# Three expert tiles ahead of the last routing step, and one score matmul fewer for each slot, in an attention, mixture-of-experts and Mish kernel

## The chip, the cores and the metric

The kernel is one program on one core of a Trainium2 chip. The core has TensorE (matmuls, called PE in the profile, with its weight loads as PEld), VectorE (DVE), ScalarE (ACT) and GpSimd (POOL), and SyncE (SP), which here only issues DMAs. ScalarE and GpSimd can issue DMAs too. The metric is the device time of one execution in microseconds (us), taken as the median of several runs.

## The reference

Three stages run one after the other on 4 batches of 576 tokens with 8 heads of 64:

```python
scores = q @ k.T / sqrt(64)                    # per batch and head, 576 x 576
scores = where(scores >= rowmax - tau, scores, -1e9)
attn = softmax(scores); x = attn @ v            # to (2304, 512)

logits = x @ w_gate + modality_bias[modality_id]     # 8 experts
e = argmax(logits); gate = softmax(logits)[e]
out[e rows] = gate * (relu(x @ w1[e]) @ w2[e])       # 512 -> 1024 -> 512

h = out @ w_in                                   # 512 -> 2048
y = (h * tanh(softplus(h))) @ w_out              # 2048 -> 512
```

All data is float32. With these inputs only two experts get tokens: 16 tiles of 128 rows for the first and 3 for the second.

## The kernel before

**Attention** (`attention_phase`) runs over 80 slots, `NS`. A slot is 128 query rows (64 in every fifth slot) of one pair of heads; five slots make a pair, four pairs a batch (20 slots, `PER`). The slots are software-pipelined: in step c of the loop TensorE does the scores of slot c (`scores`), attn times v of slot c-3 (`pv`), the transposes of slot c-2 (`turn`) and the per-head rows of slot c-3 (`rows_out`, which also multiplies by the gate weights). VectorE scales the scores into SBUF and finds the row's extreme (`copy_scores`, L519), and masks (`probs`, L532). ScalarE does the exponentials (L433) and copies the transposed probabilities out of PSUM (`evacuate`, L442). GpSimd adds the threshold (`find_limit`, L254). Head a of the pair lies on partitions 0 to 63 and head b on 64 to 127, so a full slot's scores are four float32 products of 288 columns, two for each head; for head b the first of them is made of two matmuls, of 64 and 224 columns, since b's keys are stored in another order in the probabilities than in k (L325, L326). The 64-row slot takes its two heads in two matmuls of the full 128 partitions (L332, L333).

**Routing.** When a batch's 20 slots are done, VectorE spreads its routing over the next slots, one small step each: `choose` (best expert), `ranks` on TensorE (each token's rank in its expert, by triangular matmuls L405 and L407), `place` and `fill_rows`; then GpSimd scatters the batch's rows to the DRAM tensor `xs`, grouped by expert (L272, five indirect DMAs, one per slot). A row of `xs` has 576 values: for each head 64 of x and 8 of the gate product; into two of these the gate value and the row number are written. For the last batch nothing is left to overlap with, and these steps stand in a row. Then ScalarE writes eight blocks of 128 zero rows behind the last row of each expert (L476) and VectorE computes the tables of tiles and experts. From batch 0 the kernel already knows one used expert (`find_lead`); GpSimd loads its w1 and w2 in attention and splits w1 into a high and a low part there (L286, L288).

**Experts** (`expert_phase`). An outer loop runs over the used experts (a rank), an inner one over its tiles. For each tile TensorE transposes x (`turn_x`, L833), multiplies by w1 in two halves (L845 to L847: high by high, high by low, low by high), transposes the hidden values (`turn_h`, L856) and multiplies by w2 (L869 to L871). SP issues, for tile i+2, the load of x, 64 of every 72 values of a row (L798), and of the two values gate and row number (L802), and then the store of the finished tile. At the start of a rank SP loads the next expert's `wa` and `wb`, 2 MB each, and ScalarE and VectorE split w2 (L921, L959); at its end they split the next w1 (L933, L968). GpSimd meanwhile loads and splits `w_in` for the last stage (L774 to L784).

**Mish stage** (`mish_phase`): six chunks of 384 rows; its first rows are loaded from ScalarE (`load_y`, L1059).

The functions that the diff touches, with the line numbers of the profile:

Of the kernel before, what the change touches and what calls it, by code (L numbers as in the profile page):

```python
# [46 lines left out]
VBD, VREST, VCOLS = 2 * QT * D, 2 * QT * D + P, 2 * QT * D + 2 * P  # L47
ROUTE, RANK = PER + 3, 7
LOAD_AT, SPLIT_AT = ROUTE + RANK + 10, ROUTE + PER - 1
ALL_CONSTS = 18  # L50
GATE_COL, ID_COL = D, D + 1
# [6 lines left out]
MAXT = LAST + 2  # L58
# [29 lines left out]
def attention_phase(nc, t, io):  # L88
# [4 lines left out]
    scattered = t["scattered"]  # L93
    sb, sem = placer(nc, t["arena"]), t["sem"]

# [29 lines left out]
    lead_key = sb("lead_key", [1, 2, E])  # L125
    before = sb("before", [1, E, E])
# [15 lines left out]
    last = sb("last", [1, 1])  # L142
    tcl = sb("tcl", [1, MAXT])
    tcl128 = sb("tcl128", [1, MAXT])
    x = sb("x", [P, 2, TT, XW])
    qk = sb("qk", [P, 2, 2 * S + P])
# [4 lines left out]
    otsb = sb("otsb", [P, 2, P])  # L151

# [30 lines left out]
    ends_known = sem("ends_known")  # L183

# [13 lines left out]
    def sync(sp):  # L198
# [8 lines left out]
        for n in range(2, PAIRS):  # L207
            u = n % 2
            sp.wait_ge(scores_done, TT * (n - 1))
            sp.dma_start(qk[:, u], io["qk"][n]).then_inc(qk_in[u], 16)  # L210
            sp.wait_ge(pv_done, TT * (n - 1))
            sp.dma_start(vsb[:, u], io["v"][n]).then_inc(v_in[u], 16)

    def gpsimd(pool):
# [3 lines left out]
        pool.memset(t["ysb"][:, YRING - 1, DM:], 0.0).then_inc(consts, 1)  # L218
# [21 lines left out]
        for h in range(2):  # L240
            rows = slice(h * D, h * D + D)
            if h:
                pool.wait_ge(wx_done, 2 * HP)
            for i in range(HP):
                pool.tensor_copy(wx[rows, i, h, 0:D], ident[rows, rows]).then_inc(wx_done, 1)
                pool.tensor_copy(wx[rows, i, h, D:HW], wg[rows, i, :]).then_inc(wx_done, 1)
# [18 lines left out]
        def scatter(b, tt):  # L265

            if tt == 0:
                pool.wait_ge(slot_done, b + 1)
                pool.wait_ge(rows_full, b + 1)
            rows = P if tt < QT else REM  # L270
# [10 lines left out]
        def split_lead(piece):  # L281

            cols = slice(piece * 512, piece * 512 + 512)
            if piece == 0:
                pool.wait_ge(w1_in, 16)
            pool.tensor_copy(w1_hi[:, cols], w_raw[:, cols]).then_inc(split_own, 1)  # L286
            pool.wait_ge(split_own, piece + 1)
            low = pool.tensor_tensor(w1_lo[:, cols], w_raw[:, cols], w1_hi[:, cols].bitcast(F32), ALU.subtract)  # L288
            if piece % 2:
                low.then_inc(w1_ready, 1)  # L290
# [3 lines left out]
        for c in range(NS + 1):  # L294
# [5 lines left out]
            if b >= 0 and 11 <= k < 11 + TT:  # L300
                scatter(b, k - 11)
            if c == LOAD_AT:
                load_lead()
            if SPLIT_AT <= c < SPLIT_AT + WCOLS // 512:
                split_lead(c - SPLIT_AT)
# [3 lines left out]
    def tensor(pe):  # L309
        pe.wait_ge(consts, ALL_CONSTS)  # L310

        def scores(n):
# [7 lines left out]
            if tt < QT:  # L320
# [7 lines left out]
                pe.matmul(b_bank[:, 1, :], qb, kb[:, HALF - REM:QT * P],  # L328
                          start=True, stop=True).then_inc(scores_done, 1)
# [24 lines left out]
        def pv(n):  # L354
# [19 lines left out]
            else:  # L374
                for j in range(QT + 1):
                    if j == QT:
                        pe.wait_ge(rest_out, n + 1)
                    for h in range(2):
                        if j < QT:
                            v = vsb[:, u, (h * QT + j) * D:(h * QT + j + 1) * D]  # L380
# [31 lines left out]
        for c in range(NS + 3):  # L412
# [4 lines left out]
            if 2 <= c < NS + 2:  # L417
                turn(c - 2)
# [5 lines left out]
        ranks(B - 1)  # L424

    def scalar(act):
# [32 lines left out]
        for c in range(NS + 3):  # L459
# [6 lines left out]
            if 2 <= c < NS + 2:  # L466
# [6 lines left out]
        act.wait_ge(ends_known, 1)  # L473
        for e in range(E):
            row = act.value_load(tab["ends"][0:1, e:e + 1], min_val=e * CAP, max_val=e * CAP + N)
            act.dma_start(io["xs"][bass.ds(row, P), :], t["zrow"][:]).then_inc(t["padded"], 16)  # L476

    def vector(dve):
# [95 lines left out]
        def choose(b, k):  # L574
# [3 lines left out]
            if k == 0:  # L578
                dve.wait_ge(x_done, 3 * HP * (b + 1))
                note(dve.tensor_reduce(lg[:], x[:, b % 2].rearrange("p t (h c) -> p t c h", h=H)[:, :, D:HW, :],  # L580
                                       AX.X, ALU.add))
            elif k == 1:
                note(dve.tensor_tensor(lg[:], lg[:], btok[:, tts, :], ALU.add))
# [42 lines left out]
        def find_lead(k):  # L626
# [3 lines left out]
            if k == 0:  # L630
                dve.tensor_scalar(tab["lead"][:], chosen[0:1, 0:1], -1.0, None, ALU.mult).then_inc(lead_ready, 1)
# [10 lines left out]
        for c in range(NS + 3):  # L642
# [15 lines left out]
            if b >= 0:  # L658
# [5 lines left out]
                elif b == 0 and k < RANK + 7:  # L664
                    find_lead(k - RANK - 3)
        for k in range(RANK):
            choose(B - 1, k)
        for k in range(3):
# [8 lines left out]
        first, rank, row0 = ahead[:, 0], ahead[:, 1], ahead[:, 2]  # L677
        step(dve.tensor_tensor(count, base8[0:1], ebase[0:1], ALU.subtract))
# [4 lines left out]
        cube = [1, 3, E, E]  # L683
        step(dve.tensor_reduce(totals[:], per_e[:, 0:2], AX.X, ALU.add))
        note(dve.tensor_copy(tab["counts"][:], totals[:]))
        note(dve.tensor_scalar(last[:], totals[:, 0:1], 1.0, None, ALU.subtract))
        step(dve.tensor_tensor(prods[:], per_e[:].unsqueeze(2).to_broadcast(cube),
# [3 lines left out]
        note(dve.tensor_scalar(tcl[:], tiota[:], last[:], None, ALU.min))  # L691
        note(dve.tensor_scalar(tcl128[:], tiota[:], last[:], float(P), ALU.min, ALU.mult))
# [20 lines left out]
        note(dve.tensor_copy(by_e[:, 1], first))  # L713
# [7 lines left out]
        dve.sem_inc(tables, 1)  # L721

# [3 lines left out]
def expert_phase(nc, t, io):  # L726
# [17 lines left out]
    x_hi_done = sem("x_hi_done")  # L744
    relu_done = sem("relu_done")
# [9 lines left out]
    def counts(eng):  # L755

        eng.wait_ge(tables, 1)
        tiles = eng.value_load(tab["counts"][0:1, 0:1], min_val=NT, max_val=LAST)
# [4 lines left out]
    def span(eng, r):  # L763

        return (eng.value_load(tab["ranks"][0:1, 1, bass.ds(r, 1)], min_val=0, max_val=LAST - 1),
                eng.value_load(tab["ranks"][0:1, 2, bass.ds(r, 1)], min_val=1, max_val=LAST))
# [23 lines left out]
    def sync(sp):  # L790
        tiles, ranks = counts(sp)

        def load_x(i):
            row = sp.value_load(tab["rows"][0:1, 0, bass.ds(i, 1)], min_val=0, max_val=E * CAP - P)
            if not (isinstance(i, int) and i == 0):
                sp.wait_ge(x_turned, i)
            src = io["xs"][bass.ds(row, P), :]
            sp.dma_start(xrow[:].rearrange("p (h d) -> p h d", h=H),  # L798
                         src.rearrange("p (h c) -> p h c", h=H)[:, :, 0:D]).then_inc(x_in, 16)
            if not (isinstance(i, int) and i < YRING):  # L800
                sp.wait_ge(y_stored, 16 * (i + 1))
            sp.dma_start(ysb[:, bass.ds(i % YRING, 1), DM:YW],  # L802
                         src[:, GATE_COL:ID_COL + 1]).then_inc(x_in, 16)

        def store_y(i):
            row = sp.value_load(tab["rows"][0:1, 1, bass.ds(i, 1)], min_val=0, max_val=N)
            sp.wait_ge(y_out, i + 2)
# [3 lines left out]
        sp.sem_inc(y_stored, 16 * YRING)  # L811
        sp.wait_ge(scattered, 16 * TT * B)
        sp.wait_ge(t["padded"], 16 * E)
        load_x(0)
# [579 lines left out]
```

## Time and profile before

| what | value |
|---|---|
| median of 3 runs | 1047.02 us (1046.71 to 1047.98) |
| the profiled execution's own time | 1049.75 us |
| its span, first to last instruction | 1048.1 us |
| mean granted TensorE clock | 0.974 |
| TensorE busy | 981.8 us, 94% |
| VectorE busy | 673.2 us, 64% |
| ScalarE busy | 503.7 us, 48% |
| GpSimd busy | 466.1 us, 44% |
| DMA | 62.19 MB, 59 GB/s over the span |

Times within the execution are counted from the span's start. The stages lie there as follows: attention until about 330 us, the end of routing until 359.78, the experts until about 610, the Mish stage until 1048. The chain of waits gives TensorE 84% of the span, so what counts is the few places where TensorE stands still and, where it doesn't, how many matmuls it has. Clock rows are shares of full speed: 1.00 is 2.4 GHz and 0.50 is 1.2 GHz.

### The profile page before, as it was taken

The numbers are of one execution on the slowest core, as the hardware profiler recorded it, in microseconds if no ns is written. First come the engines' busy times: TensorE is split into PE (matmuls) and PEld (weight loads), VectorE is DVE, ScalarE is ACT, GpSimd is POOL, SyncE is SP. The second block draws the span as 40 slices with busy tenths as digits, with TensorE's granted clock in tenths as the row PEclk, the third lists the DMA queues.
The fourth block names the chain that finished last, engine by engine and source line by source line (L and its number), as shares of the span: only waits on it lengthen the run. The fifth ranks groups of instructions, "written<-read, shape, count | busy, mean of one in ns | idle before, by whom it ended". The sixth has DMA issues, their size and how long they took to land.

```text
span 1048.1 us, 17884 instructions
## 1 busy us (share of the span) xinstructions
PE 981.8 (94%) x6304; PEld 825.5 (79%) x6305; DVE 673.2 (64%) x1200; ACT 503.7 (48%) x952; POOL 466.1 (44%) x558
## 2 busy tenths in 40 slices
PE   6999999999995399999999779999999999999995
PEld 4878877878874288888887668888889888889894
DVE  5788788788785321111115068988879878888773
ACT  3666666666662122222225155554545455545542
POOL 3222235633232663000000027767777777777774
PEclk9999999999998599999999899999999999999998
DMA  2111126122111762111112440000101000000000
GB/s 88 62 51 59 54 90 238 49 90 82 44 50 47 247 206 70 50 40 47 43 40 62 158 121 1 31 1 31 31 31 31 1 31 1 11 21 1 31 1 31
DMA packets 41849, 62.19 MB, mean 59 GB/s; under 512 B 27825, under 2 KB 27825, under 8 KB 41009
## 3 DMA queue, kind: packets, MB, share of 16 engines
q1 hardware_dynamic: 35744, 39.69, 12.2%
q0 software_dynamic: 4480, 18.42, 4.9%
q10 hardware_dynamic: 1552, 3.15, 0.9%
q8 instruction: 42, 0.69, 0.3%
q14 instruction: 31, 0.25, 0.1%
HBM read 43.86 MB, written 17.39 MB: 58 GB/s over the span
## 4 chain that ended last, share of the span: by engine, by line
PE 84%; DVE 6%; DMA 2%; issue 2%; ACT 2%; ACTq 1%; SPq 1%; POOL 1%; POOLq 0%; DVEq 0%
PE psum L369 6%; PE psum L1136 6%; PE psum L1121 6%; PE psum L1119 6%; PE psum L1138 5%; PE psum L1137 5%; PE psum L1120 5%; PE psum L341 4%; DVE rr L1210 3%; PE psum L869 3%; PE psum L845 3%; PE psum L871 3%; PE psum L870 3%; PE psum L847 3%; PE psum L846 3%; PE psum L345 3%
## 5 line engine op out<-in xcount | busy, mean ns | idle before, releaser
L1210 DVE RECIPROCAL rr<-rr 128x384 f32<-128x384 f32 x96 | 244.0, 2542 | 0.9 <-ACT rr L1164 0.9
L1072 POOL TENSOR_TENSOR uu<-uu,ex 128x384 f32<-128x384 f32 x96 | 97.5, 1015 | 291.6 <-ACT uu L1158 291.5
L433 ACT ACTIVATE prob<-ssb,smin 128x576 f32<-128x576 f32 x144 | 111.7, 777 | 112.3 <-DVE ssb L519 112.3
L519 DVE TENSOR_SCALAR_CACHE_REDUCE ssb<-psum,tauk 128x576 f32<-128x576 f32 x144 | 112.7, 816 | 54.6 <-PE psum L328 47.3
L1119 PE MATMUL psum<-x2T_hi,w_in_hi 128*128 128x384 f32 x384 | 132.4, 345 | 5.9 <-DVE gg L1216 3.6
L254 POOL TENSOR_TENSOR limit<-smin,margin 128x2 f32<-128x2 f32 (+1 forms) x80 | 58.2, 727 | 169.3 <-DVE ssb L519 169.1
L1121 PE MATMUL psum<-x2T_hi,w_in_lo 128*128 128x384 f32 x384 | 130.6, 340 | 0.0
L1120 PE MATMUL psum<-x2T_lo,w_in_hi 128*128 128x384 f32 x384 | 130.0, 338 | 0.0
L948 DVE TENSOR_TENSOR hT_lo<-psum,hT_hi 128x512 fp32r<-128x512 f32 x38 | 26.3, 691 | 160.3 <-ACT hT_hi L899 160.3
L1136 PE MATMUL psum<-w_hi,g_hi 128*128 128x512 f32 x288 | 114.7, 398 | 4.3 <-ACT osb L1187 2.5
L1138 PE MATMUL psum<-w_hi,g_lo 128*128 128x512 f32 x288 | 113.8, 395 | 0.0
L1137 PE MATMUL psum<-w_lo,g_hi 128*128 128x512 f32 x288 | 113.7, 395 | 0.0
L532 DVE SCALAR_TENSOR_TENSOR prob<-ssb,limit,prob 128x576 f32<-128x576 f32 x144 | 112.7, 815 | 0.0
L1078 POOL TENSOR_TENSOR rr<-uu,rr 128x384 f32<-128x384 f32 x96 | 97.7, 1018 | 28.9 <-DVE rr L1210 28.7
L1164 ACT ACTIVATE rr<-uu 128x384 f32<-128x384 f32 x96 | 50.5, 526 | 116.5 <-POOL uu L1072 116.5
L1083 POOL TENSOR_TENSOR g_lo<-gg,g_hi 128x384 fp32r<-128x384 f32 x96 | 100.6, 1048 | 0.7 <-ACT g_hi L1170 0.3
L1155 ACT ACTIVATE ex<-ex 128x384 f32<-128x384 f32 x96 | 50.6, 527 | 70.4 <-DVE ex L1205 70.3
L893 ACT ACTIVATE hid<-psum 128x512 f32<-128x512 f32 x38 | 22.8, 599 | 128.0 <-PE psum L847 128.0
L1119 PEld LDWEIGHTS psum<-x2T_hi,w_in_hi 128*128 128x128 f32 x384 | 73.2, 191 | 10.9 <-DVE gg L1216 5.5
L1205 DVE TENSOR_SCALAR ex<-psum 128x384 f32<-128x384 f32 x96 | 52.9, 551 | 41.6 <-PE psum L1121 41.6
L1120 PEld LDWEIGHTS psum<-x2T_lo,w_in_hi 128*128 128x128 f32 x384 | 73.3, 191 | 3.3
L369 PEld LDWEIGHTS psum<-pt,vsb 128*64 128x64 f32 x1024 | 54.6, 136 | 26.0 <-ACT pt L442 18.3
(188 smaller groups left out, 2236.2 us busy)
## 6 DMA issues: line engine op xcount, KB each, us to landing
qk<-in_qk_dram SPq DMA_DIRECT2D x16, 640.0 KB, 4.0
vsb<-in_v_dram SPq DMA_DIRECT2D x16, 384.0 KB, 3.3
xrow<-xs SPq DMA_DIRECT2D x21, 256.0 KB, 3.0
ys<-ysb SPq DMA_DIRECT2D x19, 257.0 KB, 3.0
stage<-in_w_in_dram POOLq DMA_DIRECT2D x16, 256.0 KB, 3.6
wa<-in_wa_dram SPq DMA_DIRECT2D x2, 2048.0 KB, 8.8
wb<-in_wb_dram SPq DMA_DIRECT2D x2, 2048.0 KB, 11.1
yrow<-ys SPq DMA_DIRECT2D x5, 771.0 KB, 4.6
```

The lines of the kernel that those rows point to most:

```text
L369: pe.matmul(ot_bank[h * D:(h + 1) * D, :], vsb[:, u, (h * QT + j) * D:(h * QT + j + 1) * D], pt[:, w, (h * QT + j) * P:(h * QT + j + 1) * ...
L433: act.activation(prob[:, n % 3, cols], ssb[:, w, cols], ACT.Exp, bias=smin[:, w, h:h + 1], scale=-1.0).then_inc(exp_done, 1)
L519: dve.tensor_scalar(ssb[:, w, h * S:(h + 1) * S].rearrange("p (a q) -> p a q", a=2), b_bank if h else a_bank, factor, BIG, ALU.mult, ALU.m ...
L532: dve.scalar_tensor_tensor(out=prob[:, n % 3, cols], in0=ssb[:, w, cols], scalar=limit[:, w, h:h + 1], in1=prob[:, n % 3, cols], op0=ALU.i ...
L1083: pool.tensor_tensor(g_lo[:, n % 4], gg[:, n % 2], g_hi[:, n % 4].bitcast(F32), ALU.subtract).then_inc(g_lo_done, 1)
L1119: pe.matmul(h_bank[n % 4], w_in_hi[:, k, cols], xT_hi[w][:, k], start=(k == 0), stop=False)
L1120: pe.matmul(h_bank[n % 4], w_in_hi[:, k, cols], xT_lo[w][:, k], start=False, stop=False)
L1121: last = pe.matmul(h_bank[n % 4], w_in_lo[:, k, cols], xT_hi[w][:, k], start=False, stop=(k == KT - 1))
L1136: pe.matmul(out_bank[j], g_hi[:, n % 4, q], w_out_hi[half][:, fh], start=(f == 0), stop=False)
L1137: pe.matmul(out_bank[j], g_hi[:, n % 4, q], w_out_lo[half][:, fh], start=False, stop=False)
L1138: last = pe.matmul(out_bank[j], g_lo[:, n % 4, q], w_out_hi[half][:, fh], start=False, stop=(f == FT2 - 1))
L1210: dve.reciprocal(rr[:, n % 4], rr[:, n % 4]).then_inc(r_done, 1)
```

## The change

1. **Scores.** On the host b's keys are stored already turned by 64, so its first product is one matmul of 288 columns. The values v get 256 more columns in a matching order (a load of `vsb` grows from 384 KB to 512 KB).
2. **Row layout.** For head b of each pair the gate columns now stand behind x, for head a before it, so that x of a pair lies in 128 adjacent values. Whole rows of 576 values are loaded in one DMA, and ScalarE copies gate and row number out of them (`gate_of`). Inside the expert loop ScalarE issues this load, behind its last operation of the tile. VectorE adds the gate logits in two reductions and an add instead of one reduction.
3. **Three early tiles.** The first three tiles of the known expert are full once three batches are scattered. SP clears their rows in `xs` before pair 8 is loaded, and loads them at the end of attention; TensorE, ScalarE and VectorE compute them among the last slots and the last batch's routing, in an order written out by hand. The last batch's scatter waits until all three are loaded. The zero rows are written from SP's queue, after ends and loads are known. Tables and loops are shifted by the tiles done.
4. **Weights.** GpSimd splits both weights of the first expert in attention: 16 pieces in slots 42 to 63, where before 8 pieces of w1 alone lay in slots 42 to 49. ScalarE and VectorE still split w2 again when the loop over the experts begins.

```diff
 def scores(n):
-                pe.matmul(b_bank[:, 0, 0:REM], qb, kb[:, QT * P:S], start=True, stop=True)
-                pe.matmul(b_bank[:, 0, REM:HALF], qb, kb[:, 0:HALF - REM], start=True, stop=True)
+                pe.matmul(b_bank[:, 0, :], qb, kb[:, 0:HALF], start=True, stop=True)
...
 attention, sync:
+            if n == CLEAR_AT:
+                sp.wait_ge(lead_ready, 1)
+                for i in range(EARLY):
+                    row = sp.value_load(tab["early"][0:1, i:i + 1], min_val=i * P, max_val=(E - 1) * CAP + i * P)
+                    sp.dma_start(io["xs"][bass.ds(row, P), :], t["zrow"][:]).then_inc(cleared, 16)
...
+        sp.wait_ge(scattered, 16 * TT * (B - 1))
+        for i in range(EARLY):
+            row = sp.value_load(tab["early"][0:1, i:i + 1], min_val=i * P, max_val=(E - 1) * CAP + i * P)
+            early["load_row"](sp, i, row)
+        sp.wait_ge(ends_known, 1)
+        sp.wait_ge(t["x_in"], 16 * EARLY)
+        for e in range(E):
+            row = sp.value_load(tab["ends"][0:1, e:e + 1], min_val=e * CAP, max_val=e * CAP + N)
+            sp.dma_start(io["xs"][bass.ds(row, P), :], t["zrow"][:]).then_inc(t["padded"], 16)
+        sp.wait_ge(tables, 1)
+        sp.wait_ge(scattered, 16 * TT * B)
+        sp.wait_ge(t["padded"], 16 * E)
+        early["load_x"](sp, EARLY)
+        for i in range(EARLY):
+            sp.wait_ge(y_out, i + 1)
...
 attention, gpsimd:
+                if b == B - 1:
+                    pool.wait_ge(t["x_in"], 16 * EARLY)
...
 attention, tensor (the loop now ends at NS + 1):
+        turn_x, up_half, down = early["pe"](pe)
+        pv(NS - 2)
+        pe.wait_ge(copied, units(NS))
+        turn_x(0)
+        turn(NS - 1)
+        rows_out(NS - 2)
+        up_half(0, 0, 0)
+        pv(NS - 1)
+        pe.wait_ge(main_out, NS)
+        up_half(0, 1, 0)
+        rows_out(NS - 1)
+        turn_x(1)
+        down(0, 0, lambda: ranks(B - 1))
+        for i in range(1, EARLY):
+            up_half(i, 0, 0)
+            up_half(i, 1, 0)
+            turn_x(i + 1)
+            down(i, 0)
...
 attention, scalar:
+        copy_out(NS - 2)
+        x_hi(0)
+        gate_of(0)
+        evacuate(NS - 1)
+        relu(0, 0)
+        copy_out(NS - 1)
+        h_hi(0, 0)
+        relu(0, 1)
+        x_hi(1)
+        gate_of(1)
+        h_hi(0, 1)
         gate_exps(B - 1)
...
+        act.wait_ge(tables, 1)
+        early["load_x"](act, EARLY + 1)
 attention, vector:
+        invert(NS - 2)
+        normalise(NS - 2)
+        x_lo(0)
+        h_lo(0, 0)
+        invert(NS - 1)
+        normalise(NS - 1)
         for k in range(RANK):
             choose(B - 1, k)
+        x_lo(1)
+        h_lo(0, 1)
...
         note(dve.tensor_scalar(last[:], totals[:, 0:1], 1.0, None, ALU.subtract))
+        h_lo(1, 0)
+        x_lo(2)
+        h_lo(1, 1)
         step(dve.tensor_tensor(prods[:], per_e[:].unsqueeze(2).to_broadcast(cube),
...
 experts:
+    def load_row(eng, i, row):
+        if not (isinstance(i, int) and i == 0):
+            eng.wait_ge(x_turned, i)
+            eng.wait_ge(gate_done, i)
+        eng.dma_start(xrow[:], io["xs"][bass.ds(row, P), :]).then_inc(x_in, 16)
...
+        def gate_of(i):
+            act.wait_ge(x_in, 16 * i + 16)
+            if not (isinstance(i, int) and i < YRING):
+                act.wait_ge(y_stored, 16 * (i + 1))
+            out = ysb[:, bass.ds(i % YRING, 1), :].rearrange("p o d -> p (o d)")
+            act.copy(out[:, DM:YW], xrow[:, GATE_COL:ID_COL + 1]).then_inc(gate_done, 1)
...
 expert loop, sync:
-            sp.wait_ge(w2_ready, WP * (r + 1))
+            sp.wait_ge(w2_ready, WP * (r + 2))
             sp.dma_start(wb[:], io["wb"][bass.ds(following, 1)]).then_inc(t["w2_next"], 16)
             with sp.Fori(first, end) as i:
-                load_x(i + 2)
                 store_y(i)
 expert loop, scalar:
                 x_hi(i + 1)
+                gate_of(i + 1)
                 h_hi(i, 1)
+                load_x(act, i + 2)
```

## Rows read from the trace of the kernel before

**Rows 1.** The chain of waits in two slots of attention: start us, us, what.

```profile
120.69 0.48 PE psum L332 x2
...
121.66 1.02 PE psum L369 x16
...
124.33 0.26 PE psum L324
...
125.14 0.12 PE psum L327
...
125.62 1.02 PE psum L369 x16
```

**Rows 2.** Busy time by stretch: us, PE, PEld, DVE, ACT, POOL, PEclk, DMA share, GB/s.

```profile
159.00:178.00 19.00, 19.00 (x190) 15.15 (x189) 14.94 (x44) 12.27 (x25) 7.37 (x12) 1.00 0.57 211
178.00:197.00 19.00, 18.63 (x181) 14.71 (x182) 16.49 (x48) 12.06 (x24) 14.95 (x20) 1.00 0.39 146
```

**Rows 3.** The chain of waits from the last slots to the first tile.

```profile
324.97 1.09 PE psum L369 x16
...
327.39 0.47 DVE x L560
...
329.25 0.46 PE psum L396 x2
...
333.50 2.08 PE psum L407 x10
...
336.45 0.17 DVE slots L611
...
347.88 3.88 DMA xs<-zrow
...
353.45 2.57 DMA ysb<-xs
...
357.83 0.70 DVE xT_lo L941
...
359.78 0.79 PE psum L845
```

**Rows 4.** Busy time by stretch of 5 us in the gap.

```profile
330.00:335.00 5.00, 2.17 (x11) 2.17 (x11) 2.98 (x14) 0.24 (x1) 0.00 (x0) 0.58 0.00 2
345.00:350.00 5.00, 0.00 (x0) 0.00 (x0) 0.00 (x0) 0.00 (x0) 1.17 (x2) 0.50 0.91 260
```

**Rows 5.** The chain of waits through the first expert's tiles.

```profile
366.58 0.44 PE psum L856 x4
...
379.18 0.44 PE psum L856 x4
...
416.72 0.44 PE psum L856 x4
```

**Rows 6.** VectorE's w2 split, from 360 to 372, then from 556 to 572.

```profile
L959 DVE TENSOR_TENSOR w_lo<-wb,w_hi 128x1024 fp32r<-128x1024 f32 x4 | 6.9, 1780 | 2.5 <-ACT w_hi L921 2.5
...
L959 DVE TENSOR_TENSOR w_lo<-wb,w_hi 128x1024 fp32r<-128x1024 f32 x4 | 4.6, 1221 | 0.0
```

**Rows 7.** ScalarE's timeline at the last tiles.

```profile
580.38 0.59 ACT L899 CAST hT_hi<-psum 128x512 fp32r<-128x512 f32 x1 [1.24 <-PE psum L856]
...
601.79 0.59 ACT L899 CAST hT_hi<-psum 128x512 fp32r<-128x512 f32 x1 [1.24 <-PE psum L856]
```

**Rows 8.** SyncE's timeline at the change of expert.

```profile
573.30 0.37 SPq L823 DMA_DIRECT2D wb<-in_wb_dram  x1
574.59 0.59 SPq L798 DMA_DIRECT2D xrow<-xs  x1
```

**Rows 9.** The chain of waits at the last tile and the Mish stage's start.

```profile
575.64 11.99 DMA ysb<-xs
...
605.22 4.91 DMA yrow<-ys
610.18 0.89 PE psum L1108 x6
```

More of the change, by code:

```diff
@@ L470, in scalar @@
                 gate_exps(b)
-        gate_exps(B - 1)
[L473 to L476, printed above, removed]
+        x_hi, gate_of, relu, h_hi, previous_y = early["act"](act)
+        copy_out(NS - 2)
[9 more added lines that the diff above has]
+        h_hi(0, 1)
+        gate_exps(B - 1)
+        for i in range(1, EARLY):
+            relu(i, 0)
+            h_hi(i, 0)
+            previous_y(i)
+            relu(i, 1)
+            x_hi(i + 1)
+            gate_of(i + 1)
+            h_hi(i, 1)
+        act.wait_ge(tables, 1)
+        early["load_x"](act, EARLY + 1)
     def vector(dve):
@@ L857, in turn_h, with down @@
             last.then_inc(h_turned, 1)
-        def down(i, r):
-            pe.wait_ge(y_out, i + 1)
+        def down(i, split, between=None):
+            if not (isinstance(i, int) and i == 0):
+                pe.wait_ge(y_out, i)
             for f in range(FT1):
@@ L872, in down, with on_act @@
             last.then_inc(down_done, 1)
-        pe.sem_inc(down_done, 1)
-        turn_x(0)
-        pe.wait_ge(tables, 2)
-        tiles, ranks = counts(pe)
-        with pe.Fori(0, ranks) as r:
-            first, end = span(pe, r)
-            with pe.Fori(first, end) as i:
-                up(i, r)
-                turn_x(i + 1)
-                down(i, r)
-    def scalar(act):
+        return turn_x, up_half, down
+    def on_act(act):
         def x_hi(i):
@@ L950, in h_lo, with tensor, scalar, vector @@
                               ALU.subtract).then_inc(h_out, 1)
-        x_lo(0)
+        return x_lo, h_lo
+    t["early"] = {"load_row": load_row, "load_x": load_x, "pe": on_pe, "act": on_act, "dve": on_dve}
+    def tensor(pe):
+        turn_x, up_half, down = on_pe(pe)
+        pe.wait_ge(tables, 2)
+        tiles, ranks = counts(pe)
+        with pe.Fori(0, ranks) as r:
+            first, end = span(pe, r)
+            with pe.Fori(first, end) as i:
+                up_half(i, 0, WP * r)
+                up_half(i, 1, WP * r)
+                turn_x(i + 1)
+                down(i, WP * (r + 1))
+    def scalar(act):
+        x_hi, gate_of, relu, h_hi, previous_y = on_act(act)
+        act.wait_ge(w2_in, 16)
+        act.sem_inc(t["w2_next"], 16)
+        act.wait_ge(tables, 2)
+        tiles, ranks = counts(act)
+        with act.Fori(0, ranks) as r:
+            first, end = span(act, r)
+            act.wait_ge(t["w2_next"], 16 * (r + 1))
+            act.wait_ge(down_done, first)
+            for k in range(WP):
+                cols = slice(k * PIECE, (k + 1) * PIECE)
+                act.copy(w2_hi[:, cols], wb[:, cols]).then_inc(w2_hi_done, 1)
+            with act.Fori(first, end) as i:
+                relu(i, 0)
+                h_hi(i, 0)
+                previous_y(i)
+                relu(i, 1)
+                x_hi(i + 1)
+                gate_of(i + 1)
+                h_hi(i, 1)
+                load_x(act, i + 2)
+            act.wait_ge(t["w1_next"], 16 * (r + 1))
+            act.wait_ge(up_done, 2 * end)
+            for k in range(WP):
+                cols = slice(k * PIECE, (k + 1) * PIECE)
+                act.copy(w1_hi[:, cols], wa[:, cols]).then_inc(w1_hi_done, 1)
+        t["load_y"](act, 0)
+        previous_y(tiles)
+        act.wait_ge(x_in, 16 * tiles + 32)
+    def vector(dve):
+        x_lo, h_lo = on_dve(dve)
         tiles, ranks = counts(dve)
```

259 lines of the change are left out of this document (144 added, 115 removed).

## The prediction

> **What bounds the kernel now.** I read the page first: TensorE is busy 94% of the span and 84% of the chain of waits, so a change pays in two ways only, by taking matmuls off TensorE or by filling a stretch in which it stands still. The slices of the page show such stretches at two places. The first is the end of routing. In the chain of waits [rows 3] attention's last product rows start at 329.25; routing reaches the slots at 336.45, eight blocks of zero rows land at 347.88 + 3.88 = 351.76, the first tile's load ends at 353.45 + 2.57 = 356.02 and the first matmul of a tile starts at 359.78. The stretches of 5 us show TensorE empty and its clock at 0.50 there, 1.2 GHz [rows 4]. The second place is the last tile: `turn_h`'s output is copied at 580.38 and then at 601.79, 21.41 us apart [rows 7], where a tile otherwise takes (416.72 - 379.18) / 3 = 12.51 us [rows 5]. The 8.9 us too many are a wait for the load of x: SP issues it at 574.59, behind the 2 MB of `wb` at 573.30 [rows 8], and the chain of waits follows it for 11.99 us [rows 9]; the rest is the low clock after it. Between these places TensorE never waits: in attention it is busy 19.00 of 19.00 us [rows 2], and the tiles follow each other by its own time.
>
> **Scores.** In a full slot the scores take 125.62 - 124.33 = 1.29 us of the chain, the first two products, with head b's in two parts, 0.81 us, the second two 0.48; the 64-row slot's scores take 121.66 - 120.69 = 0.97 [rows 1]. With one matmul for head b the first two are the same work as the second two, so between 0.48 (nothing saved is lost) and 0.61 (an overhead of 0.13 at the change of weights stays): a gain of 0.20 to 0.33, for 64 full slots 13 to 21 us. I take 0.29, nearer the 64-row slot: 18.6 us. What can take it back is another engine. Five slots last 19.2 us now and would last 18.0. VectorE has 14.94 us of work in 19 without weight splitting and 16.49 with it [rows 2], so it still fits, at 83 to 92%, but in single slots with little to spare; there TensorE already lost 19.00 - 18.63 = 0.37 us with seven or eight splits. There will be 16 splits and less slack. I allow 0.2 us for each, 3.2, and 0.4 for the longer `choose`. Attention: 15 us less. Bounds: 0 (all of it lost to VectorE) and 20.5.
>
> The w2 split on GpSimd has no cost of its own while this cover holds: GpSimd has 14.95 of 19 us in the densest stretch [rows 2], and the added eight pieces go to other slots. What it does to VectorE is open from 0 to this: a VectorE subtraction of 1024 columns took 1780 ns beside GpSimd's splitting and 1221 ns alone [rows 6], 0.56 more; at two mask steps in each of 16 slots that is 18 us.
>
> The Trainium skill, page "SBUF — State Buffer", section "SBUF: two separate sides", speaks against this part: VectorE instructions with two SBUF inputs and GpSimd instructions that read SBUF take one shared port pair in turn, and the loser stands until the other is done. The row on w2 agrees in direction; the stretch of attention shows 1.55 us more VectorE work with seven or eight splits, routing steps included, so much less than full blocking. By the rule in full, attention would gain nothing and the sum below would give 1012; by the stretch, it is the 3.2 us allowed.
>
> The three cleared blocks, the early DMAs and 128 KB more of v for each pair lie in a stage where DMA is 0.17 to 0.57 busy, a pair (18 us) ahead of their use; cost nothing, and only if a load of qk or v were late by more than that would TensorE wait. The five small counting steps of VectorE, one in a slot, are about 0.2 us each in VectorE's slack.
>
> **The gap.** The work now goes: the product of slot 78 starts at 324.97 and its chain reaches VectorE's step on the rows at 327.39 [rows 3]; in between come four new transposes of x, 0.44 us as such a group takes [rows 5]. Then VectorE does the rows (0.47) and, queued behind them, the low part of x (0.70) [rows 3], and the first early matmul starts at 324.97 + 2.42 + 0.44 + 0.47 + 0.70 = 329.0. From there TensorE has work: three tiles, 37.5 us; the last slot's product, some 0.9; its rows, 0.5; the ranks, of which the second group took 2.08 us at the low clock and should take half at the full one, 1.3 in all. The third tile ends at 329.0 + 37.5 + 2.7 = 369.2.
>
> Is everything else in time? Routing takes 336.62 - 329.25 = 7.4 us from the last rows to the slots [rows 3]. The last rows move to 329.0 + 6.0 (half a tile) + 0.9 = 335.9, so the slots come at 343.3, with VectorE's early steps fitting in while TensorE works. The scatter's new wait, for the third early load, is over by then: that load goes out when the second tile is transposed, some 337, and needs about 3. The zero rows move from ScalarE's to SP's queue; if SP needs as long, 351.76 - 336.62 = 15.1 us, they land at 358.4. SP's next load (4.3 us as before) lands at 362.7. The fourth tile's x is wanted halfway through the third tile, at 363. That is a slack of 0.3 us, the tightest point of the change. The tables have VectorE steps of tile 1 queued before them, which wait for TensorE until about 353; the 4.5 us of table steps behind them end at 358, just no later than the zero rows.
>
> Then the loop begins. w2 is split again there: ScalarE's first copy, 1.2 us, VectorE's four subtractions, 6.9 beside GpSimd's `w_in` work [rows 6], and the low part of the hidden values, 0.7, end 8.8 us after the third tile, where TensorE wants them after 6.5, plus its own register loads for the loop. So the fourth tile costs 2.4 us more: it ends at 369.2 + 12.5 + 2.4 = 384.1. The fifth tile's first transpose group comes 4.35 us later, at 388.5, against 416.72 [rows 5]. Gap: 28.2 us less. Bounds: 30.6 if no engine is late at the loop's start, 22 if the fourth x is 3 us late and the clock falls, which costs another 3.
>
> **Row loads.** Inside a rank ScalarE issues the load at the tile's end, some 10 us before its use, and a load takes 3: hidden. At the change of expert ScalarE can issue the last tile's load at 571.9, ahead of `wa` and `wb`, and TensorE wants it at about 582. I take the whole 8.9 us as won. The same meeting occurs new in the fourth tile, where `wa` and `wb` of the next expert are now loaded: the row load is ahead by about 1 us there too. Against it stands ScalarE's time: the register load and the DMA issue, 1.1 us, now lie before the w1 copies at the change of expert and before the Mish stage's first load, whose 4.91 us are on the chain [rows 9]. Both are near the path: 1.1 and 1.0 us more. Bounds of the part: -9 to +3.
>
> The Trainium skill, page "DMA: Bandwidth & Descriptors", section "Issuing engines are not separate DMA queues", says that another issuing engine saves only issue time and that transfers still interleave. By it the gain hangs on the load's being first, not on the queue; were the load to share the engines with the weights until they are done, the sum would be 9 us worse. No row of before shows a row load issued just ahead of weights.
>
> **Sum.** -15 - 28.2 - 8.9 + 2.1 = -50.0. The profiled execution took 1049.75 us with a span of 1048.1; it becomes 999.7. Its time is 2.7 above the median, 1047.02, so I predict 997.0.
>
> **Rivals.**
> 1. Attention gets no faster: VectorE beside GpSimd becomes its bound, by the price above. For it speaks the 0.56 us on the w2 rows, against it that VectorE idles in 2.5 of 19 us even while splitting. 1012.
> 2. Row loads come late at one or two of three places, the fourth tile (slack 0.3), the loop's first tiles and the last tile beside `wa` and `wb`: each costs up to the 8.9 us measured, the low clock included. 1001 to 1012, centre 1006.
> 3. Slower than before: every row load in the loop, 16 tiles, lands after its use, since ScalarE issues it later than SP did. It must take 50 / 16 = 3.1 us more than the 10 us it has, so 13 us each time; the decisive point is landing at 10 us. It did so once, beside the weights [rows 9], and else lands in 3. Time then 1048 or more.
> 4. More than forecast: no stall at the loop's start and 0.33 in each slot, 990.
> 5. The early tiles aren't computed, because the known expert has no three full tiles after three batches; it has 16 tiles of 19 in all, so this is as good as excluded.
>
> **How the numbers follow.** Forecast, 992 to 1003: 0.55. Rival 1: 0.15. Rival 2: 0.20. Rival 4: 0.07. Rival 3: 0.02; the rest 0.01. The range 988 to 1010 takes in the forecast, most of rivals 2 and 4 and half of rival 1. Within 0.2% of before, about what this measurement can tell, I put 0.01; slower 0.02; faster 0.97.
>
> **What would show it.** Scores of a full slot near 1.0 us in the chain, five slots in about 18 us, VectorE under 95% with splits. TensorE without a gap over 1.5 us between the last slot and the third tile, and its clock at 1.00 there. The fourth x landed before 363 less what attention gained. The fifth tile's transposes about 43 us earlier than 416.72. The copies at the last tiles 12.5 us apart. Wrong would make it: VectorE or GpSimd in front of TensorE in most slots of attention; a wait of TensorE for a row load; or zero rows from SP that take longer than from ScalarE.

## The result, and the profile after

The changed kernel takes 1013.72 us (median of 4 runs, 1012.36 to 1015.50) against 1046.87 for the kernel before in the same comparison. The ratio is 0.9687, with a 95% interval of 0.9664 to 0.9709: 33 us faster. The forecast was 997.0 with a range of 988 to 1010, so the time lies above the range. The direction and both places of the gain were right; the sum was 17 us too large. Two executions in later comparisons, one of the changed kernel of 1891.67 us and one of the kernel before of 5393.29, are left out of the ratios, and nothing here explains them.

In the profiled executions the own time goes from 1049.75 to 1012.94, 36.8 us, since before's profiled run was 2.9 above its median and after's 0.8 below. The 36.8 us can be divided at points that both traces have:

| stretch | before | after | difference | predicted |
|---|---|---|---|---|
| start to the product of slot 78 | 324.97 | 318.09 | -6.9 | -15 |
| to the fifth tile's first hidden copy | 92.2 | 65.0 | -27.2 | -28.2 |
| to the 16th tile's (11 tiles) | 137.6 | 141.5 | +3.8 | 0 |
| to the 18th's (change of expert) | 25.5 | 26.6 | +1.0 | +1.1 |
| to the last tile's | 21.4 | 12.5 | -8.9 | -8.9 |
| to the first matmul of the Mish stage | 11.9 | 14.7 | +2.8 | +1.0 |
| to the end | 434.4 | 433.0 | -1.5 | 0 |

The last row has a difference of TensorE's clock beside it: in the first 4 us of the Mish stage's matmuls the granted clock was 0.57 before (from 613.68) and 1.00 after (from 578.34). A second profile of the changed kernel has 0.60 there and is 1.6 us longer as a whole, so this row need not be a gain of the change.

The chain of waits in attention, where [rows 1] showed the scores with head b in two parts:

```profile
121.50 0.44 PE psum L373
...
122.19 0.23 PE psum L375
...
122.67 1.02 PE psum L416 x16
```

A full slot's scores now take 122.67 - 121.50 = 1.17 us, not 1.00. The second pair is 0.48, as before; the first is 0.69 where it was 0.81. The same view at two 64-row slots gives the time of five slots, 18.84 us against 19.19 before:

```profile
80.18 0.48 PE psum L379 x2
...
99.02 0.48 PE psum L379 x2
```

The stretches of the same length as in [rows 2] and those of the old gap [rows 4]:

```profile
178.00:197.00 19.00, 18.90 (x185) 14.63 (x184) 16.63 (x51) 12.72 (x26) 15.01 (x19) 1.00 0.21 65
345.00:350.00 5.00, 5.00 (x24) 4.05 (x24) 3.65 (x14) 1.20 (x4) 0.00 (x0) 1.00 0.60 222
385.00:390.00 5.00, 3.52 (x13) 3.06 (x14) 0.69 (x1) 1.02 (x4) 3.36 (x5) 0.66 0.97 374
```

TensorE is busy nearly all of the 19.00 us in the stretch with splits, VectorE 16.63, and in the middle of the old gap TensorE is busy at a granted clock of 1.00. The last row belongs to a wait that follows below. The chain of waits from the last slots on, for [rows 3]:

```profile
318.09 1.09 PE psum L416 x16
...
320.87 0.46 DVE x L641
321.32 0.61 DVE xT_lo L1037
321.98 0.50 PE psum L965
...
363.42 0.25 PE psum L994
...
371.40 0.61 DVE hT_lo L1044
372.15 0.47 PE psum L992
```

The product of slot 78, the rows (0.46) and x's low part (0.61) lead to the first early matmul at 321.98, 3.89 us after the product began; 4.03 were forecast. The three tiles end at 363.67. TensorE could begin the fourth tile's second half at about 370.7, but VectorE is still in the second splitting of w2, and the hidden values' low part starts at 371.40; TensorE idles for 1.47 us. The next wait was not in the sum. SP's timeline, then ScalarE's, then the chain:

```profile
336.86 10.21 SPq L244 DMA_DIRECT2D xs<-zrow  x8
352.80 0.35 SPq L901 DMA_DIRECT2D xrow<-xs  x1
...
374.02 0.35 SPq L942 DMA_DIRECT2D wa<-in_wa_dram  x1
374.56 0.35 SPq L944 DMA_DIRECT2D wb<-in_wb_dram  x1
```

```profile
374.68 0.35 ACTq L901 DMA_DIRECT2D xrow<-xs  x1
...
383.11 0.59 ACT L1021 CAST hT_hi<-psum 128x512 fp32r<-128x512 f32 x1 [1.24 <-PE psum L976]
...
399.42 0.59 ACT L1021 CAST hT_hi<-psum 128x512 fp32r<-128x512 f32 x1 [1.24 <-PE psum L976]
```

```profile
374.68 11.75 DMA xrow<-xs
...
386.48 1.12 PE psum L953 x4
```

The sixth tile's row load leaves ScalarE at 374.68, 0.66 us behind `wa` and 0.12 behind `wb`; it takes 11.75 us, and TensorE, which wants these rows in the middle of the fifth tile, waits. The copies are 16.31 us apart instead of 12.51; TensorE stands for 2.0 of the 3.8 us, and the rest goes with the lower clock behind the wait. The zero rows and the fourth tile's row load (issued 352.80) were in time. At the change of expert the order is the other way round; ScalarE's timeline, then SP's:

```profile
542.53 0.35 ACTq L901 DMA_DIRECT2D xrow<-xs  x1
```

```profile
542.68 0.35 SPq L942 DMA_DIRECT2D wa<-in_wa_dram  x1
```

The last tile's row load is 0.15 us ahead of `wa`, lands in 2.7 us and is waited for by nobody. The last tiles, for [rows 7], and the Mish stage's start, for [rows 9]:

```profile
551.16 0.59 ACT L1021 CAST hT_hi<-psum 128x512 fp32r<-128x512 f32 x1 [1.24 <-PE psum L976]
...
563.67 0.59 ACT L1021 CAST hT_hi<-psum 128x512 fp32r<-128x512 f32 x1 [1.24 <-PE psum L976]
```

```profile
568.41 5.81 DMA yrow<-ys
...
574.26 2.84 PE psum L1252 x12
...
578.34 0.41 PE psum L1263
```

The last two tiles are 12.51 us apart. But the first rows' load is issued 4.74 us after the last tile's copy instead of 3.43 (568.41 - 563.67; before 605.22 - 601.79), so 1.3 us later, and takes 5.81 us instead of 4.91.

### The profile page after: what moved, and what is told of

Same layout as the page of the kernel before. It is cut to its first block, busy times and chain, and to the rows that moved or that the text cites. A ratio compares the mean times of both kernels' runs of the same rounds, so it can differ in the third digit from the quotient of the medians.

```text
span 1011.3 us, 17645 instructions
## 1 busy us (share of the span) xinstructions
PE 969.3 (96%) x6176; PEld 805.7 (80%) x6177; DVE 675.2 (67%) x1223; ACT 505.0 (50%) x971; POOL 483.7 (48%) x573
## 4 chain that ended last, share of the span: by engine, by line
PE 84%; DVE 6%; issue 3%; ACT 2%; DMA 2%; POOL 1%; ACTq 0%; DVEq 0%; POOLq 0%
PE psum L416 6%; PE psum L1280 6%; PE psum L1265 6%; PE psum L1263 6%; PE psum L1282 6%; PE psum L1281 6%; PE psum L1264 6%; PE psum L373 4%; PE psum L388 4%; DVE rr L1354 3%; PE psum L992 3%; PE psum L994 3%; PE psum L993 3%; PE psum L965 3%; PE psum L967 3%; PE psum L966 3%
## 5 line engine op out<-in xcount | busy, mean ns | idle before, releaser
L416 PEld LDWEIGHTS psum<-pt,vsb 128*64 128x64 f32 x1024 | 54.7, 136 | 26.4 <-ACT pt L506 18.3
```

Source lines behind the costliest of these rows:

```text
L416: pe.matmul(ot_bank[h * D:(h + 1) * D, :], vsb[:, u, (h * QT + j) * D:(h * QT + j + 1) * D], pt[:, w, (h * QT + j) * P:(h * QT + j + 1) * ...
```

## The experiments

All edits are made to the changed kernel. Ratios are to the kernel before, measured at the same time on the same chip. The changed kernel itself was run again, as a yardstick, beside three of the edits; for the others, "above the changed kernel" compares medians of different chips.

**Head b's product in two.**

```diff
-                pe.matmul(b_bank[:, 0, :], qb, kb[:, 0:HALF], start=True, stop=True)
+                pe.matmul(b_bank[:, 0, 0:REM], qb, kb[:, 0:REM], start=True, stop=True)
+                pe.matmul(b_bank[:, 0, REM:HALF], qb, kb[:, REM:HALF], start=True, stop=True)
```

> The changed kernel with head b's first product again in two matmuls, of 64 and 224 columns; nothing else differs. Theory A (the saved matmul is worth only what the two chains of waits show, five slots in 19.19 us before and 18.84 after, so 0.35 us for each of 16 pairs): 5.6 us slower than the changed kernel, about 1019, and five slots in 19.2 us again. Theory B (the single matmul is worth 0.29 us a slot as predicted, and the larger loads of v or the splits on GpSimd took the rest back): the undone edit costs 12 to 18 us, 1026 to 1032, or five slots stay near 18.8 us because something else sets them.

Measured: 1017.47 us, ratio 0.9721 (0.9705 to 0.9737), 3.7 us above the changed kernel. The chain of waits at two 64-row slots:

```profile
63.06 0.48 PE psum L380 x2
...
82.25 0.48 PE psum L380 x2
```

Five slots take 19.19 us again, as before, 0.35 more than with one matmul; 16 pairs make 5.6 us, and in the trace the product of slot 78 starts 6.0 us later than in the yardstick's (324.25 against 318.21). The medians show less, 3.7, but the two ratios' intervals leave room for 5.6. Theory A holds: with the larger loads and the doubled splitting in place, five slots take what they took before, so these take nothing back.

**The first pair twice.**

```diff
                 pe.matmul(b_bank[:, 0, :], qb, kb[:, 0:HALF], start=True, stop=True)
+                pe.matmul(a_bank[:, 0, :], qa, ka[:, 0:HALF], start=True, stop=True)
+                pe.matmul(b_bank[:, 0, :], qb, kb[:, 0:HALF], start=True, stop=True)
```

> The changed kernel with the first pair of score matmuls, one for each head, issued twice in every full slot. Theory A (a pair of half-height products takes 0.48 us and the 0.20 us ahead of the first are paid once at the change from full height): the scores of a full slot take 1.17 + 0.48 = 1.65 us in the chain. Theory B (each group that begins in the first bank costs 0.68): 1.85 us.

The chain of waits in one full slot:

```profile
90.20 0.44 PE psum L373
...
91.86 1.02 PE psum L418 x16
```

91.86 - 90.20 = 1.66 us. A repeated pair costs 0.49 and the 0.20 us ahead of the first are paid once a slot: theory A. This rests on one profiled execution, 1040.68 us.

**Scores ahead of the row products.**

```diff
+        scores(0)
         for c in range(NS + 1):
-            if c < NS:
-                scores(c)
             if c >= 3:
                 pv(c - 3)
             if c >= 2:
                 turn(c - 2)
+            if c + 1 < NS:
+                scores(c + 1)
             if c >= 3:
```

> The changed kernel with the scores of the next slot placed between the transposes and the row products, so that they no longer follow a row product. Theory A (some 0.2 us stand ahead of the first pair of half-height score matmuls because their weights can't be loaded behind any full-height matmul): no change, within 2 us of the changed kernel's 1013.7, and the scores of a full slot still take 1.17 us in the chain. Theory B (the 0.2 us belong to what the row product leaves, its 144 columns and its wait for ScalarE): scores in about 1.0 us, 64 slots by 0.2 is 13 us, about 1001.

Measured: 1051.70 us, ratio 1.0046 (1.0030 to 1.0063), 38 us above the changed kernel. Neither theory had that time. The chain of waits in one slot:

```profile
83.80 0.11 PE psum L397
83.91 0.44 PE psum L373
...
85.08 0.39 PE psum L443 x2
85.47 0.22 PE psum L447 x2
...
85.71 0.17 DVE rinv L646
...
86.35 1.09 PE psum L416 x16
```

On the question asked theory A holds: behind transposes too the scores take 85.08 - 83.91 = 1.17 us. The time is a new wait. The row products (L443, L447) now stand straight ahead of the next slot's product (L416), which waits until VectorE has taken the rows; 0.66 us of this slot pass on that (85.69 to 86.35). Three of its five slots wait so, 1.9 of the 2.4 us by which five slots have grown (21.26 from 86.35 to 107.61, against 18.84). In the old order the scores lay between the two and hid it.

**Two early tiles.**

```diff
-EARLY = 3
+EARLY = 2
...
         h_lo(1, 0)
-        x_lo(2)
-        h_lo(1, 1)
...
         dve.sem_inc(tables, 1)
+        x_lo(2)
+        h_lo(1, 1)
         for i in range(2, EARLY):
```

> The changed kernel with two early tiles instead of three; VectorE's low part of the third tile's x and of the second tile's hidden values moves behind the tables, since that tile's x now waits for them. Theory A (the early tiles are worth the time in which TensorE would wait for tables and zero rows): TensorE waits for the third tile's x from about 344 to 356 us, 11 to 12 us, then some 3 us at the low clock; 1027 to 1029. Theory B (two tiles cover most of the gap, the third only moves work): under 4 us slower.

Measured: 1023.36 us, ratio 0.9783 (0.9766 to 0.9799), 9.6 us above the changed kernel. A stretch of the gap, and the chain there:

```profile
345.00:350.00 5.00, 0.00 (x0) 0.00 (x0) 4.52 (x20) 0.00 (x0) 0.00 (x0) 0.82 0.64 236
355.00:360.00 5.00, 5.00 (x18) 4.04 (x17) 1.38 (x2) 1.02 (x3) 3.24 (x5) 0.65 0.33 106
```

```profile
350.25 3.31 DMA xrow<-xs
353.61 1.11 PE psum L953 x4
```

TensorE stands still until 353.61 and then has a granted clock of 0.65 in the stretch from 355, on its way from 1.2 to 2.4 GHz, as theory A has it. The fifth tile's copy is 14.8 us later than in the yardstick (397.31 against 382.50), which is theory A's size, but the sixth's only 10.7 later (409.83 against 399.15). Here too a row load goes out behind both weight loads (374.19) and takes 11.68 us, but TensorE comes to it later and stands for 0.6 us, with a granted clock of 1.00 behind it (385 to 390). So the third early tile is worth some 14 us in the gap, and the late row load of the loop takes 4 of them back. With three tiles TensorE comes to the fourth x at 357.17, halfway through the third tile, and that load has landed by 356.2, so the third tile covers the whole of the wait. A fourth early tile was not tried.

**Row loads on SP's queue.**

```diff
             with sp.Fori(first, end) as i:
+                load_x(sp, i + 2)
                 store_y(i)
...
                 h_hi(i, 1)
-                load_x(act, i + 2)
```

> The changed kernel with the loop's row loads, still whole rows, back on SP's queue ahead of each store; the three early tiles and the row layout stay. Theory A (the row load's place relative to the two weight loads decides, and SP always issues it behind them): the wait at the last tile comes back, 21.4 us between the last two tiles' copies instead of 12.5, and the one at the fifth tile stays or grows, since its load moves further behind; 9 to 12 us slower, 1023 to 1026. Theory B (whole rows instead of 64-value pieces make the load fast enough beside the weights): no wait at the last tile, within 2 us of 1013.7.

Measured: 1020.28 us, ratio 0.9746 (0.9729 to 0.9763), 6.5 us above the changed kernel. SP's timeline and ScalarE's copies at the last tiles:

```profile
547.12 0.33 SPq L944 DMA_DIRECT2D wb<-in_wb_dram  x1
548.42 0.33 SPq L901 DMA_DIRECT2D xrow<-xs  x1
```

```profile
554.41 0.59 ACT L1022 CAST hT_hi<-psum 128x512 fp32r<-128x512 f32 x1 [1.24 <-PE psum L977]
...
574.48 0.59 ACT L1022 CAST hT_hi<-psum 128x512 fp32r<-128x512 f32 x1 [1.24 <-PE psum L977]
```

Whole rows alone don't cure the wait: 1.30 us behind `wb` the load takes 12.5 us and the last two tiles are 20.07 us apart. In the fifth tile, where it goes out 1.31 us behind `wb`, it takes 14.2 us, and the copies are 20.63 us apart instead of the yardstick's 16.65. The cause is the place, theory A, and at the last tile's copy the kernel is 10.9 us behind the yardstick. The total is below 9 to 12: ScalarE issues the Mish stage's first rows 1.2 us sooner behind that copy (3.54, yardstick 4.72), the first matmul follows that issue 1.7 us sooner (8.48, yardstick 10.18), and the last 1.4 us lie in the stage itself, whose first 4 us ran at a granted clock of 1.00, the yardstick's at 0.60.

**The changed kernel again, as a yardstick.**

> The changed kernel itself, run beside the three edits that follow so that they can be compared on one chip. Every theory expects about 1013.7 us, 0.969 of before.

Measured: 1013.81 us, ratio 0.9687 (0.9675 to 0.9700). Its fifth and sixth tiles' copies are 16.65 us apart.

**Weights behind the row load.**

```diff
+            sp.wait_ge(x_in, 16 * (first + 3))
             sp.wait_ge(w1_ready, WP * (r + 1))
             sp.dma_start(wa[:], io["wa"][bass.ds(following, 1)]).then_inc(t["w1_next"], 16)
```

> The changed kernel; SP waits before each load of the next expert's weights until the row load issued in the first tile of that expert has landed. Theory A (the fifth expert tile waits 3.8 us because its row load is issued at 374.68, behind both weight loads at 374.02 and 374.56, and shares the DMA engines with them): the wait is gone, tiles 12.5 us apart there, 3.5 to 4 us faster. Theory B (GpSimd's loads of the last stage's weights, which run at the same time, make the row load late): it stays late, within 1 us of the changed kernel.

Measured: 1007.66 us, ratio 0.9633 (0.9621 to 0.9646), 6.1 us below the yardstick. ScalarE's timeline:

```profile
374.09 0.35 ACTq L901 DMA_DIRECT2D xrow<-xs  x1
...
382.52 0.59 ACT L1022 CAST hT_hi<-psum 128x512 fp32r<-128x512 f32 x1 [1.24 <-PE psum L977]
...
395.04 0.59 ACT L1022 CAST hT_hi<-psum 128x512 fp32r<-128x512 f32 x1 [1.24 <-PE psum L977]
```

The row load leaves at the same time as ever, and the copies are 12.52 us apart, 4.1 less than in the yardstick, while GpSimd's loads go on beside it. Theory A; the profiled executions are 7.0 us apart, of which 4.3 stand at the last tile's copy, 1.3 more at the first matmul of the Mish stage and 1.4 in it, which no theory had: the stage's first 4 us ran at a granted clock of 1.00 here and of 0.60 in the yardstick.

**w2 split once.** The first expert's w2 is used as GpSimd split it in attention, and the waits count one splitting fewer.

```diff
-        with act.Fori(0, ranks) as r:
+        def one_expert(r):
             first, end = span(act, r)
-            act.wait_ge(t["w2_next"], 16 * (r + 1))
-            act.wait_ge(down_done, first)
-            for k in range(WP):
+            if not isinstance(r, int):
+                act.wait_ge(t["w2_next"], 16 * (r + 1))
+                act.wait_ge(down_done, first)
+                for k in range(WP):
...
+        one_expert(0)
+        with act.Fori(1, ranks) as r:
+            one_expert(r)
...
-                down(i, WP * (r + 1))
+                down(i, WP * r)
```

> The changed kernel without the second splitting of the first expert's w2 when the loop begins; the first expert is written out ahead of the loop on ScalarE and VectorE. Theory A (the fourth tile's second half waits for that splitting, the hidden values' low part being queued behind it on VectorE until 372.0): 2 to 2.4 us faster. Since SP's weight loads no longer wait for it either, they go out earlier against the row load, so the 3.8 us wait at the fifth tile may shrink or grow by up to 3. Theory B (TensorE's own register loads at the loop's start hold it as long): under 0.7 us.

Measured: 1007.25 us, ratio 0.9624 (0.9611 to 0.9636), 6.6 us below the yardstick. ScalarE's and SP's timelines:

```profile
368.12 0.59 ACT L1021 CAST hT_hi<-psum 128x512 fp32r<-128x512 f32 x1 [1.25 <-PE psum L976]
...
371.94 0.35 ACTq L901 DMA_DIRECT2D xrow<-xs  x1
...
380.66 0.59 ACT L1021 CAST hT_hi<-psum 128x512 fp32r<-128x512 f32 x1 [1.24 <-PE psum L976]
...
393.19 0.59 ACT L1021 CAST hT_hi<-psum 128x512 fp32r<-128x512 f32 x1 [1.24 <-PE psum L976]
```

```profile
373.30 0.35 SPq L942 DMA_DIRECT2D wa<-in_wa_dram  x1
```

The fourth tile to the fifth takes 12.54 us instead of 14.2: 1.7 us for the split itself, somewhat under theory A's 2 to 2.4. The larger part is the way it changes the meeting: the row load leaves at 371.94, 2.1 us earlier than in the yardstick (374.08), `wa` only 0.2 earlier (373.30, there 373.46), so the row load is ahead, and the 4.1 us wait is gone as well.

**The first rows on GpSimd.**

```diff
-        t["load_y"](act, 0)
         previous_y(tiles)
...
+        t["load_y"](pool, 0)
         pipeline(pool, [(3, g_low), (0, u), (1, quotient), (5, scatter_out)], DEPTH)
```

(The load gets a semaphore of its own.)

> The changed kernel with the last stage's first row load issued by GpSimd, which is idle from about 420 us on, instead of by ScalarE behind the last tile. Theory A (that load, issued at 568.41 and landed at 574.22, is what TensorE waits for, its last expert matmul being done at about 572): 2 us faster. Theory B (ScalarE's w1 copies and VectorE's part of them end no earlier, so the first matmul of the last stage waits for those): under 0.7 us.

Measured: 1010.96 us, ratio 0.9673 (0.9659 to 0.9688), 2.9 us below the yardstick by the medians, though the ratios' intervals overlap. TensorE's timeline and the chain:

```profile
571.20 1.47 PE L1259 MATMUL psum<-ident,yrow 128*128 128x128 f32 x12
```

```profile
572.51 1.22 DVE w_lo L1111
...
575.74 0.42 PE psum L1270
```

The transposes start at 571.20 without a wait, 3.4 us earlier than in the yardstick, and the first matmul of the stage 2.8 earlier, at 575.74, against 578.50. Now VectorE's last part of the w1 splitting stands in front of it, so theory B names the next limit, but the profile's gain is A's.

**Two and three edits together.** First `w2` split once and the first rows on GpSimd, then both with SP's wait for the row load.

> The changed kernel with two edits at once: w2 of the first expert split once, and the last stage's first row load on GpSimd. Theory A (they act at places a stretch apart, so their gains add): 6.6 + 2.9 = 9.5 us faster than the changed kernel, 1004.3. Theory B (the last stage's start is then held by the w1 splitting on VectorE, which moves with the first edit anyway): 1 us or more is missing from the sum, over 1005.3.

> The two edits of the run before, and SP's wait for the row load ahead of the weights. Theory A (with w2 split once the row load at the fourth tile is issued at 371.94, ahead of the weights at 373.30, so the wait has nothing left to cure): within 1 us of the run before, 1004.3. Theory B (the row load was only just ahead, and the order helps at both places): 1 to 2 us faster than it.

Measured: 1005.20 us, ratio 0.9603 (0.9589 to 0.9616) for two, and 1004.85 us, 0.9600 (0.9586 to 0.9613) for three. The gains add, to within 1 us (8.6 us of 9.4), and the third edit does nothing measurable once the row load is ahead by itself. The version with two edits beats both kernels, the changed one by 8.6 us.

## Why the prediction was wrong

**Scores, the step that failed.** The text says that the first pair is "between 0.48 (nothing saved is lost) and 0.61 (an overhead of 0.13 at the change of weights stays)" and takes 0.29 us a slot. The first pair measured 0.69. Its overhead is 0.20 us, paid once in a slot (the first pair issued twice adds 0.49), and it stood in the old 0.81 as well, so only 0.12 us of that could be saved; the 64-row slot was the wrong neighbour, as its scores use the full height. Of the 0.12 another quarter is lost elsewhere in the slot, 0.35 us being left for five slots: 5.6 us for 16 pairs. With the edit undone the trace has 6.0 and the medians 3.7; between the kernels before and after it is 6.9 up to slot 78. The forecast had 18.6. The allowance of 3.6 us for VectorE, on the other hand, wasn't needed: five slots take 18.85 us from one 64-row slot to the next in the stretch with splits (175.62 to 194.47) and 18.84 without. Net the term was 8.1 us too large.

The Trainium skill, page "TensorE: Matmul & The Clock Gate", section "The mechanism", says that a weight load overlaps running matmuls only when their row groups differ. The three chains agree only in part: 0.20 us stand ahead of the first half-height pair, behind row products and behind transposes, but none ahead of the second, which loads into the same row groups again; in the slot at 121.50 its weights load from 121.78, while the first pair's product in the same rows, begun at 121.78, is running. The rule of the Trainium skill, page "SBUF — State Buffer", section "SBUF: two separate sides", which in full would have left attention without a gain, did not come about as a limit here: attention gained 6.9 us, and twice the splitting left TensorE's five slots as they were. How long VectorE and GpSimd blocked each other in it no run here separates.

**The gap, right.** 27.2 us against 28.2. The forecast's times don't have attention's gain taken off; with the measured 6.9 us put back the first early matmul is at 328.9 (329.0 forecast) and the third tile's end at 370.6 (369.2). The loop's start came as worked out, 8.5 us from the third tile's end to the fourth's second half, with 8.8 forecast. The step called tightest, the fourth x, had about 1 us of room instead of 0.3: issued at 352.80, it took 3.4 us to land, and TensorE came for it at 357.17. What released it was not the zero rows, as forecast, but VectorE's tables, ready at 351.95; the zero rows had landed some 3 us before that, 13 us after the slots were known instead of 15. With two early tiles, where fewer steps stand ahead of the tables, the same load was there at 353.56.

**Row loads, right at the last tile and wrong at the loop's first.** The last tile gave its 8.9 us, with some luck: the forecast has the row load issued at 571.9, 0.95 us ahead of `wa` at 572.85, and it was 0.15 us ahead (542.53 and 542.68). But the text says of the meeting with the next expert's weights that "the row load is ahead by about 1 us there too". It was 0.66 us behind. The delay that the prediction itself had priced, VectorE's second splitting of w2, pushes back the tile's end and with it ScalarE's load, but hardly SP's weights: SP comes to them from the store of the third tile, which it issues as soon as ScalarE has written that output (369.37 + 0.69), and reaches `wa` 3.6 us behind that store. I had costed the splitting at 2.4 us (it measured 1.7) and not asked what it makes late. Shown by two runs: holding the weights back and removing the splitting each take the wait away. Rival 2 had this place with its size, 3.8 us of the 8.9 at most, at 0.20.

**The Mish stage's start, mis-sized.** 2.8 us instead of 1.0: 1.3 for the later issue, 0.9 for a slower load and 0.6 between its landing and the first matmul, where the twelve transposes took 2.8 us at a granted clock of 0.77 (572 to 576) and 1.5 before, at 1.00. Moving this one load to GpSimd brought the first matmul 2.8 us forward against the yardstick, the time 2.9 by the medians.

**Bookkeeping.** The execution profiled before was 2.9 us over its median, and I subtracted my sum from the median; the same sum of measured parts gives 36.8 us for the profiled pair and 33.2 for the medians. That is 3.6 of the 16.7 us; the steps above, less the 1.5 us of the last row, make 13.1. Where in the profile before its 2.9 us lie is not shown.

**The range.** It took 20.5 and 0 us as the ends of the attention term, which held, but put only rival 1's 0.15 on a small gain there, and no chance on it together with a late row load, which is what happened. The sum's own bound is a slip as well: 0.33 us in 64 slots is 21.1, not 20.5.

## What to carry to other kernels

Before pricing a removed matmul by the cheapest neighbour, look whether that neighbour also pays for the change between full-height and half-height weights; the cost of the change stays when one matmul of the group goes. Whenever a step is found to end late, follow its queue one step further: here 1.7 us of late splitting cost 4 us more by letting two 2 MB transfers pass a 288 KB one. Look also how narrow an order is that comes out right: at the change of expert the same order held by 0.15 us. A transfer that an engine wants soon is best made an explicit condition of the large ones, or the delay ahead of it removed.

## What was unexpected of the hardware

- Two half-height float32 products (64 of the 128 rows), one in each half, run side by side: the chain gives a pair of 288 columns 0.48 us, as much as a single full-height one (0.48, L379), plus 0.20 us once at the change from full height, whether row products or transposes stood before.
- A row load of 288 KB issued on ScalarE's queue 0.66 and 0.12 us behind two transfers of 2 MB from SP took 11.75 us; issued 0.15 us ahead of them, 2.7; the median of ScalarE's 17 is 2.8. On SP's own queue, 1.3 us behind them, it took 14.2 and 12.5.
- TensorE's clock was granted in full through the old gap once it had work, and at 0.66 in the stretch 385 to 390, where it had stood waiting for the row load; the group of four x transposes behind the wait takes 1.12 us, in other tiles 0.44.
- The clock at the start of the Mish stage differed between executions, of the same kernel too: over the first 4 us of its matmuls 0.57 before, 1.00 and 0.60 in the two profiles of the changed kernel, at a difference of 1.6 us in their times.
